# Turning layer 2's output with six equal transposes instead of eight unequal ones

**Profiler page.** One profiled execution on the slowest core, in us unless ns is written; L12 is line 12 of the kernel. 1 busy time (PEld: TensorE's weight loads), 2 busy tenths in 40 slices (PEclk: granted clock), 3 DMA queues, 4 the chain that ended last, 5 costly groups with the idle time before them and its releaser, 6 DMA issues.

```text
span 2515.2 us, 31420 instructions
## 1 busy us (share of the span) xinstructions
PE 2446.4 (97%) x10752; PEld 1981.1 (79%) x10752; DVE 1683.8 (67%) x1808; ACT 1588.4 (63%) x1739; POOL 1371.7 (55%) x596
## 2 busy tenths in 40 slices
PE   5999999999999999999999999999999999999999
PEld 3878778778778787787788888888888888888887
DVE  7999899899898998999764444444444444444443
ACT  4777777777777777776665555555555555555554
POOL 2555555555555555557765555555555555555554
PEclk9999999999999999999999999999999999999999
DMA  3011010010010110101110000000000000000000
GB/s 92 15 30 29 15 29 25 19 29 18 25 29 15 29 29 15 29 21 48 49 30 22 24 29 21 23 29 21 23 29 15 29 21 23 29 21 23 30 13 13
DMA packets 77431, 66.56 MB, mean 26 GB/s; under 512 B 25170, under 2 KB 62034, under 8 KB 77394
## 3 DMA queue, kind: packets, MB, share of 16 engines
q1 hardware_dynamic: 77393, 66.09, 9.1%
HBM read 40.90 MB, written 25.17 MB: 26 GB/s over the span
## 4 chain that ended last, share of the span: by engine, by line
PE 73%; DVE 12%; issue 7%; ACT 4%; POOL 3%; DVEq 0%; DMA 0%; POOLq 0%; SPq 0%; ACTq 0%
PE acc_a L268 20%; PE acc_b L274 13%; PE slot L249 8%; PE slot L250 7%; PE slot L253 7%; PE slot L251 7%; PE slot L252 7%; DVE mixed L546 4%; DVE g L603 3%; POOL g_lo L356 3%; DVE g_hi L344 2%; DVE phase L592 2%; ACT phase L494 1%; ACT phase L502 1%; PE slot L784 1%
## 5 line engine op out<-in xcount | busy, mean ns | idle before, releaser
L356 POOL TENSOR_TENSOR g_lo<-g,g_hi 128x1024 fp32r<-128x1024 f32 x512 | 1250.9, 2443 | 1113.1 <-DVE g_hi L344 916.0
L845 DVE SCALAR_TENSOR_TENSOR g<-phase,slot 128x1024 f32<-128x1024 f32 x256 | 312.8, 1222 | 672.9 <-ACT phase L819 654.8
L817 ACT ACTIVATE phase<-slot 128x1024 f32<-128x1024 f32 x256 | 263.4, 1029 | 508.1 <-PE slot L253 508.1
L485 ACT ACTIVATE phase<-slot 128x1024 f32<-128x1024 f32 x256 | 263.4, 1029 | 255.4 <-PE slot L253 253.6
L249 PE MATMUL slot<-xa_hi,in_a_hi 128*128 128x512 f32 x1024 | 405.4, 396 | 12.4 <-DVE g L603 6.7
L250 PE MATMUL slot<-xa_lo,in_a_hi 128*128 128x512 f32 x1024 | 401.0, 392 | 0.0
L251 PE MATMUL slot<-xa_hi,in_a_lo 128*128 128x512 f32 x1024 | 400.7, 391 | 0.0
L252 PE MATMUL slot<-xb,in_b_hi 128*128 128x512 f32 x1024 | 400.4, 391 | 0.0
L253 PE MATMUL slot<-xb,in_b_lo 128*128 128x512 f32 x1024 | 400.1, 391 | 0.0
L603 DVE TENSOR_TENSOR g<-phase,slot 128x1024 f32<-128x1024 f32 x256 | 310.9, 1214 | 86.0 <-ACT phase L502 85.9
L344 DVE CAST g_hi<-g 128x1024 fp32r<-128x1024 f32 x448 | 346.5, 773 | 11.2
(11 more groups left out here) (71 smaller groups left out, 2504.9 us busy)
## 6 DMA issues: line engine op xcount, KB each, us to landing
x_raw<-in_x SPq DMA_DIRECT2D x32, 384.0 KB, 3.5
out<-out_t SPq DMA_DIRECT2D x32, 384.0 KB, 2.6
mid<-y_a SPq DMA_DIRECT2D x32, 256.0 KB, 2.0
x_raw<-mid SPq DMA_DIRECT2D x32, 256.0 KB, 2.8
x_raw<-mid SPq DMA_DIRECT2D x64, 128.0 KB, 2.9
x_raw<-in_x SPq DMA_DIRECT2D x32, 128.0 KB, 3.2
mid<-y_b SPq DMA_DIRECT2D x32, 128.0 KB, 2.3
stage<-in_moe_w_out SPq DMA_DIRECT2D x4, 512.0 KB, 4.1
```

Source lines behind the costliest of these rows:

```text
L356: pool.tensor_tensor(g_lo[:, c % G_BUFS, :], g[:, c % 2, :], g_hi[:, c % G_BUFS, :].bitcast(F32), ALU.subtract).then_inc(s.g_lo_ready, 1)
```

**Old kernel.**

| What | Before |
| --- | --- |
| Time, median of 3 (lowest to highest) | 2515.07 us (2513.26 to 2516.56) |
| Profiled execution: its time, its span | 2517.18 us, 2515.2 us |
| Granted TensorE clock, mean | 0.996 |
| TensorE busy in matmuls | 2446.4 us, 97% |
| VectorE, ScalarE, GpSimd busy | 67%, 63%, 55% |
| L828 ScalarE copy of 128x768 to out_t | 813 ns, 32 times |
| L817 ScalarE activation of 128x1024 | 1029 ns |
| L316 ScalarE copy of 64x512 | 599 ns (layer 2) |
| L322 VectorE addition of 64x512 | 675 ns (layer 2) |
| L845 VectorE operation on 128x1024 | 1222 ns |
| L309 VectorE subtraction of 64x512, layer 1 | 1819 ns |
| Layer 2's transposes: L784 (128 rows), L785 (64 rows) | 128 of each |

**Computes.**

```python
x = attn_out.reshape(B * S, D)          # 16384 x 192, after the convolution
h = x @ w_in1                           # 192 -> 2048
x = (h * np.cos(h)) @ w_out1            # 2048 -> 192
h = x @ w_in2
g = np.where(h > 0.0, h, np.exp(np.minimum(h, 0.0)) - 1.0)
return g @ w_out2
```

**Patch.** The last 64 features of the 512 tokens no longer lie in y_b (64 partitions, 512 columns) but in y_b2 (128 partitions, 256 columns): the first 256 tokens in the lower partitions, the last 256 in the upper ones. ScalarE fills it by two copies, VectorE adds the other halves by two additions. TensorE turns y_a by four transposes of 128x128, then y_b2 by two of 128x128. The turned slot is copied to out_t by two activations, one for features 0 to 127 and one for features 128 to 191.

```diff
+        y_b2 = sb("y_b2", [P, TOK // 2])
...
+        HALF = TOK // 2
+
+        def take_last_output(act, i, t):
+            act.wait_ge(s2.g_free, pairs(i, G_BUFS + PAIRS * (t + 1)))
+            act.wait_ge(s2.y_free, tiles(i, t + 1))
+            act.activation(y_b2[0:DB, :], acc_b[DB:P, 0:HALF], ACT.Copy).then_inc(s2.y_b_lo_ready, 1)
+            act.activation(y_b2[DB:P, :], acc_b[0:DB, HALF:TOK], ACT.Copy).then_inc(s2.y_b_lo_ready, 1)
+            act.activation(y_a[:], acc_a[:], ACT.Copy).then_inc(s2.y_a_ready, 1)
+
+        def take_last_output_b(dve, i, t):
+            dve.wait_ge(s2.y_b_lo_ready, tiles(i, t + 1, 2))
+            dve.tensor_tensor(y_b2[0:DB, :], acc_b[0:DB, 0:HALF], y_b2[0:DB, :], ALU.add)
+            dve.tensor_tensor(y_b2[DB:P, :], acc_b[DB:P, HALF:TOK], y_b2[DB:P, :],
+                              ALU.add).then_inc(s2.y_b_ready, 1)
...
             for q in range(BLOCKS):
-                o = (q // 2) * TOK + (q % 2) * D
                 n = slice(q * P, (q + 1) * P)
-                pe.transpose(dst[:, o:o + P], y_a[:, n], ident[:])
-                mm = pe.transpose(dst[:, o + P:o + D], y_b[:, n], ident[0:DB, 0:DB])
-                if q == BLOCKS - 1:
-                    mm.then_inc(out_turned, 1)
+                pe.transpose(dst[:, n], y_a[:, n], ident[:])
+            for q in range(BLOCKS // 2):
+                n = slice(q * P, (q + 1) * P)
+                mm = pe.transpose(dst[:, TOK + q * P:TOK + (q + 1) * P], y_b2[:, n], ident[:])
+            mm.then_inc(out_turned, 1)
...
-                    turned = slots[slot2["turn"]][:].rearrange("p (a n) -> p a n", a=2)[:, :, 0:2 * D]
-                    act.activation(out_t[:].rearrange("p (a q) d -> p a (q d)", a=2), turned,
+                    turned = slots[slot2["turn"]]
+                    act.activation(out_t[:, :, 0:P], turned[:, 0:TOK].rearrange("p (q d) -> p q d", q=BLOCKS),
+                                   ACT.Copy)
+                    act.activation(out_t[:, :, P:D].rearrange("p (h j) d -> p h j d", h=2),
+                                   turned[:, TOK:TOK + HALF].rearrange("p (j h d) -> p h j d", j=2, h=2),
                                    ACT.Copy).then_inc(out_taken, 1)
```

More of the change, by code:

```diff
@@ L813, in step @@
                 if c >= 1 and k == PAIRS:
-                    take_output(act, s2, i, t)
+                    take_last_output(act, i, t)
                 if pair_exists(i, c + LEAD):
@@ L836, in step @@
                 if c >= 1 and k == PAIRS:
-                    take_output_b(dve, s2, i, t)
+                    take_last_output_b(dve, i, t)
                 if pair_exists(i, c + LEAD):
```

**Outcome.** Run time went down by 1.6%.

| What | Before | After |
| --- | --- | --- |
| Time, median (lowest to highest) | 2515.2 us (2513.26 to 2516.56) | 2475.76 us (2473.54 to 2480.23) |
| Ratio to before, 95% interval | | 0.9841 (0.9828 to 0.9853) |
| Profiled execution: its time, its span | 2517.18 us, 2515.2 us | 2476.28 us, 2474.3 us |
| Granted TensorE clock, mean | 0.996 | 0.997 |
| TensorE busy in matmuls | 2446.4 us | 2403.8 us |

The median fell by 39.4 us, 1.6%. In the kernel after, one of the turns of layer 2 looks as follows on TensorE. It is the timeline (start us, duration us, engine, what) and answers to the earlier trace rows.

What follows compares the result with a forecast made beforehand. The prediction took layer 2 to be bound by TensorE and counted 1.15 us saved per tile, 37 us over 32 tiles, with the other engines' price hidden except in the tail: 2478 us, range 2471 to 2491.

Steps and rivals of the forecast that it cites:

- TensorE bounds layer 2, so the saving comes off the end: Layer 2: matmuls follow without a gap, so what the turn loses on TensorE comes off the end, once per tile, 32 times.
- The alternation costs, not the columns: Layer 2's turn: alternating 128-row and 64-row transposes take 0.22 us each, layer 1's eight equal ones 0.099 us each.
- Six equal transposes take 0.59 us: Layer 2's turn after the change: six transposes at 0.099 us each, in place of 1.78 us, saving 1.19 us per tile.
- 1.15 us per tile: Layer 2's turn: saving counted after a possible loss where the run enters and leaves, 37 us over 32 tiles.
- The price on ScalarE and VectorE is hidden: Layer 2: some 0.2 us more on ScalarE, 0.15 us on VectorE, covered by about 1 us of slack except in the tail.
- The ways to a worse end: Additions at 1.82 us each: near 2541 us; transposes keeping 0.22 us: about 2501 us; slower by over 0.2%: 0.03.

**Why the prediction was right.**

The main cause of the measured gain, 39.4 us of 2515.2, is that the turn of layer 2's output no longer passes back and forth between 128-row and 64-row transposes. Each passage from one shape to the other costs TensorE 0.12 to 0.15 us, eight of them stood in every tile, and TensorE is the engine that sets the time of layer 2. With the same eight transposes merely put in order of shape, so that two passages are left, the kernel took 2487.5 us; with four passages 2496.4 us; with eight transposes made equal by padding, and none left, 2483.6 us. Having six in place of eight gives the rest, down to 2475.8 us.

- **TensorE bounds layer 2, so the saving comes off the end.** Right. The tile's period fell by 1.24 us (38.20 to 36.96), as much as the turn and the matmul behind it lost, and 31 of these with 1.1 us of the tail are the whole 39.4 us. Nothing was given back elsewhere.
- **The alternation costs, not the columns.** Right, but argued from layer 1's turn of its input alone, eight transposes of 128x128, which differs in sources and in place as well. With y_b padded to 128 rows the transposes still alternate between y_a and y_b, and the turn fell from 1.78 to 0.80 us, so the change of source is free. With the eight ordered by shape, the 64-row ones start 0.063 us apart, closer than the 128-row ones with 0.11 us, so they are not slow in themselves. What a passage does is seen in the weight loads: between equal shapes a load begins about 0.1 us ahead of its own transpose (1927.07 and 1927.17 with the padding), beside the one before it; at a passage the two begin together (both at 1945.82 in the kernel before).
- **Six equal transposes take 0.59 us.** Measured: 0.57 us. The price of 0.099 us each, layer 1's turn divided by eight, is not their spacing: neighbours start 0.11 us apart, and the last is followed sooner.
- **1.15 us per tile, as a part of the turn's 1.19 us is lost where the run enters and leaves.** This term was set without a row behind it, and it was too small: the tile lost 1.24 us. On entry the first transpose starts 0.46 us behind the start of the last two matmuls before it, in both kernels, so nothing is lost there; on leaving, the second first-product matmul follows the first after 0.32 us, where it was 0.34 to 0.35 us, so a little more is gained there. 31 x 0.09 = 2.8 us covers the 2.2 us between the forecast of 2478 us and the 2475.76 us measured.
- **The price on ScalarE and VectorE is hidden.** Right. The halves of the copy and of the addition were estimated at 0.38 and 0.41 us (the rows named give 0.40 for the latter); they took 0.38 us each on ScalarE, 0.41 and 0.43 us on VectorE. The slack before acc_b's overwriting, the only one that was weighed, went from 0.99 to 0.83 us. The one that is nearer was overlooked: acc_a is overwritten first, y_a's copy stands behind the copies for y_b on ScalarE, and there the slack went from 0.77 to 0.58 us. It held too. The same extra work put alone into the kernel before left it at 2515.2 us against 2515.5.
- **The ways to a worse end.** Had each of the two additions taken 1.82 us, as a subtraction of layer 1 does, TensorE would have waited for them; they took 0.41 and 0.43 us. Nor did the transposes keep 0.22 us each, which would have left the kernel near 2501 us: the spacing is set by what the neighbours are, not by a price per transpose.

What stays open is which of the two differences between the shapes makes the passage cost, the 64 rows of the stationary side or the 64 columns that move: in a square identity they go together, and no run here has 64 of the one with 128 of the other. The traces lean to the rows: where the turn begins, the moving columns go from 512 to 128 with 128 rows on either side, and there the load starts 0.23 us ahead of its transpose (1945.39 and 1945.62 in the kernel before) and nothing is lost.

**What to carry to other kernels.**

Where TensorE is the bound and works on pieces of unequal height, count the passages between shapes, not only the instructions: ordering them by shape takes no instruction more and alone brought 28.0 of 39.4 us here. Packing two half-height pieces into one full one removes the rest of the passages and the instructions too, as long as the engines that do the packing finish ahead of the matmuls that wait for them. Look at every buffer that these engines set free, not only at the one whose work was changed: here 0.58 us of slack were left at acc_a and 0.83 us at acc_b. When a trace holds the same operation at two spacings, compare what stands beside it in each before putting a price on the operation.

**What the runs showed of the hardware beyond what was expected.**

Four 64x64 transposes behind one another start 0.063 us apart, four of 128x128 0.11 us apart. So padding them to full height costs something by itself, 4 x (0.11 - 0.063) = 0.19 us in a tile, but it removes passages worth more: eight padded transposes took 0.80 us, eight grouped unpadded ones 0.92 us.

In the tail of the kernel before, TensorE sat idle for 1.49 us ahead of the last turn, and halfway through that turn the granted clock fell, in this one trace. The stretches from 2506.00 to 2509.70 and from 2509.83 to 2511.30 of that kernel (length, busy us and count for PE, PEld, VectorE, ScalarE and GpSimd, then the granted clock, DMA share, GB/s):

```profile
2506.00:2509.70 3.70, 2.21 (x11) 1.35 (x9) 0.68 (x1) 1.19 (x2) 0.00 (x0) 1.00 0.00 0
2509.83:2511.30 1.47, 1.47 (x5) 0.72 (x4) 0.00 (x0) 0.00 (x0) 0.00 (x0) 0.51 0.00 0
```

0.51 is the lower of the two levels, 1.2 of 2.4 GHz. The last four transposes began 0.40, 0.30 and 0.40 us after one another instead of 0.26, 0.20 and 0.26. In the kernel after, TensorE sat idle for 1.85 us there, and the clock stayed at 1.00 through the last turn:

```profile
2469.50:2470.20 0.70, 0.68 (x6) 0.62 (x6) 0.00 (x0) 0.00 (x0) 0.00 (x0) 1.00 0.00 0
```

From the start of the last two matmuls of the last second product to the end of the span it is 2515.2 - 2506.82 = 8.4 us before, and 2474.3 - 2467.05 = 7.3 us after: the 1.1 us of the tail. At least 0.38 us of them (1.10 against 0.72 us for the last three steps) are the clock's and not the change's. The length of the turn alone does not decide on it: with the old turn and only the other engines' part of the change, TensorE sat idle for 1.61 us ahead of the last turn, and the clock was 1.00 to its end.
